# Start of the token mixing: order of the first tile's z chain and of the identity products in three engine queues

**Profile.** One profiled execution on the slowest core, in us unless ns is written; L12 is line 12 of the kernel. 1 busy time (PEld: TensorE's weight loads), 2 busy tenths in 40 slices (PEclk: granted clock), 3 DMA queues, 4 the chain that ended last, 5 costly groups with the idle time before them and its releaser, 6 DMA issues.

```text
span 582.0 us, 8919 instructions
## 1 busy us (share of the span) xinstructions
PE 567.1 (97%) x3503; PEld 474.6 (82%) x3503; DVE 264.3 (45%) x552; ACT 215.6 (37%) x521; POOL 237.9 (41%) x253
## 2 busy tenths in 40 slices
PE   6989998999999999999999999999999999999997
PEld 4767777888888888999988888888888888888885
DVE  6999978955565462674555110223101132111112
ACT  5888865634243244232554632311101111111010
POOL 7999997534424241974576645501000002000000
PEclk9999999999999999999999999999999999999999
DMA  8998011221000003210021432201000001000002
GB/s 194 268 243 262 2 56 49 67 84 36 2 2 0 2 24 122 86 41 1 2 74 37 144 109 76 69 0 73 0 1 0 2 1 51 22 0 2 0 1 73
DMA packets 10058, 33.12 MB, mean 57 GB/s; under 512 B 1424, under 2 KB 2064, under 8 KB 10000
## 3 DMA queue, kind: packets, MB, share of 16 engines
q1 hardware_dynamic: 9216, 30.58, 18.4%
q0 software_dynamic: 480, 1.57, 0.7%
q10 hardware_dynamic: 320, 0.39, 0.2%
HBM read 29.39 MB, written 3.15 MB: 56 GB/s over the span
## 4 chain that ended last, share of the span: by engine, by line
PE 86%; DVE 8%; issue 2%; POOL 1%; ACT 1%; DMA 1%; ACTq 0%; DVEq 0%
PE banks L1142 83%; DVE e_sb L921 3%; DVE pt_own L949 1%; DVE pt_prev L950 1%; PE banks L1230 1%; DMA q_in<-qT 1%; PE banks L1321 1%; DVE fold_lo L1030 1%; POOL p_sb L554 0%; POOL e_sb L540 0%; DVE u L1135 0%; PE banks L1381 0%; PE banks L1384 0%; PE banks L1178 0%; ACT e_sb L696 0%
## 5 line engine op out<-in xcount | busy, mean ns | idle before, releaser
L1123 DVE SCALAR_TENSOR_TENSOR h_lo<-banks,h_hi 128x512 fp32r<-128x512 f32 x48 | 33.2, 691 | 195.7 <-ACT h_hi L891 195.7
L891 ACT ACTIVATE h_hi<-banks 128x512 fp32r<-128x512 f32 x48 | 28.6, 596 | 205.1 <-PE banks L1142 201.3
L1142 PE MATMUL banks<-w_hi,h_hi 128*128 128x512 f32 x192 | 75.7, 394 | 0.0
L1142 PE MATMUL banks<-un_hi,w_hi 128*128 128x512 f32 x192 | 75.1, 391 | 0.0
L1142 PE MATMUL banks<-un_lo,w_hi 128*128 128x512 f32 x192 | 75.0, 391 | 0.0
L1142 PE MATMUL banks<-w_lo,h_hi 128*128 128x512 f32 x192 | 74.9, 390 | 0.0
L1142 PE MATMUL banks<-un_hi,w_lo 128*128 128x512 f32 x192 | 74.8, 390 | 0.0
L1142 PE MATMUL banks<-w_hi,h_lo 128*128 128x512 f32 x192 | 74.8, 389 | 0.0
L331 POOL TENSOR_TENSOR w_lo<-stage_mlp,w_hi 128x512 fp32r<-128x512 f32 x32 | 41.1, 1306 | 38.2 <-ACT w_hi L317 38.2
L1142 PE MATMUL banks<-tok_hi,z_hi 128*128 128x512 f32 x192 | 50.3, 343 | 1.8 <-DVE z_lo L1008 1.8
L679 POOL DMA_INDIRECT out<-u,token_of x6 | 6.0, 998 | 110.1 <-DVE u L1135 109.2
(11 more groups left out here) (167 smaller groups left out, 1187.2 us busy)
## 6 DMA issues: line engine op xcount, KB each, us to landing
stage_mlp<-w SPq DMA_DIRECT2D x16, 512.0 KB, 3.5
v_sb<-v SPq DMA_DIRECT2D x8, 576.0 KB, 20.2
stage<-w_tok SPq DMA_DIRECT2D x6, 768.0 KB, 4.3
k_in<-kT SPq DMA_DIRECT2D x14, 198.0 KB, 14.9
q_in<-qT SPq DMA_DIRECT2D x14, 192.0 KB, 15.9
stage<-dft_s SPq DMA_DIRECT2D x3, 768.0 KB, 4.5
out<-u SPq DMA_DIRECT2D x5, 256.0 KB, 2.1
stage<-w_theta SPq DMA_DIRECT2D x2, 512.0 KB, 11.9
```

What stands on the lines that cost most here:

```text
L891: nc.scalar.activation(h_hi[:, g % 3], bank[UP_BANK[g % 3]][:], ACT.Relu).then_inc(hhi_done, 1)
L1123: nc.vector.scalar_tensor_tensor(out=h_lo[:, g % 3], in0=bank[UP_BANK[g % 3]][:], scalar=0.0, in1=h_hi[:, g % 3].bitcast(F32), op0=ALU.max ...
L1142: return pe.matmul(o, lhsT, rhs, start=start, stop=stop, skip_group_check=True)
```

**Starting point.**

| | before |
|---|---|
| median of 3 runs | 584.2 us (583.08 to 585.42) |
| profiled execution | 583.75 us, span 582.0 us |
| TensorE matmul busy | 567.1 us (97%) |
| VectorE / ScalarE / GpSimd busy | 264.3 / 215.6 / 237.9 us |
| share of the ending chain on PE | 86% |
| third tile's angles begin on PE | 88.84 us |
| batch 0's identity products begin | 92.05 us |
| first `mix` begins | 96.88 us |
| granted TensorE clock, 72 to 110 us | 1.00 |

**Task.**

```python
# q, k, v: (2, 8, 768, 64); sliding window 128, 4 sink tokens
attn = softmax(mask(q @ k.T / 8)) @ v                 # (2, 8, 768, 64)
x = attn.transpose(0, 2, 1, 3).reshape(2, 768, 512)
theta = x @ w_theta                                   # stage of this case
zr, zi = x * cos(theta), x * sin(theta)
y = w_tok_r @ zr + w_tok_i @ zi                       # over tokens
u = x + y
x2 = u + relu(u @ w_ch)
u2 = x2 + real(fft2(x2))                              # over tokens and features
out = u2 + relu(norm(u2) @ w_ch1) @ w_ch2
```

**Patch.** In ScalarE's queue the first tile's sines are placed in front of the rounding of the last duo. In VectorE's queue the last step of the second tile's angle reduction (`limit`) is placed behind the first tile's z_lo. In GpSimd's queue the first tile's x sin(theta) is placed in front of the third tile's `whole_x` and the last duo's `rest_x`, and the fourth tile's `whole_x` behind the first z_lo. In TensorE's queue 12 of the 16 identity products of batch 0 are placed in front of the third tile's angles; the last 4 stay in front of the first `mix`. No operation is added or removed.

```diff
@@ -581,24 +581,30 @@
                 if sl == DUOS:
                     rest_x(sl - LAG_PV - 1)
                     whole_x(0)
-                elif sl > DUOS:
+                elif DUOS < sl < DUOS + LAG_PV:
                     rest_x(sl - LAG_PV - 1)
                 if sl == DUOS + 2:
                     whole_x(1)
 
-            whole_x(2)
             for t in range(B * NS):
                 pool.wait_ge(sines, t + 1)
                 pool.wait_ge(xtok_copied, t + 1)
+                if t == 0:
+                    pool.wait_ge(pv, DUOS)
                 if t >= 2:
                     pool.wait_ge(zlo_i, t - 1)
                 nc.gpsimd.tensor_tensor(z_f[:, t % 2, 1], x_tok[:, t % 2], sin_full[:, t % 2],
                                         ALU.mult).then_inc(zi_made, 1)
-                if t + 3 < B * NS:
+                if t == 0:
+                    whole_x(2)
+                    rest_x(DUOS - 1)
+                elif t + 3 < B * NS:
                     whole_x(t + 3)
                 pool.wait_ge(zhi_done, t + 1)
                 nc.gpsimd.tensor_tensor(z_lo[:, t % ZR, 1], z_f[:, t % 2, 1], z_hi[:, t % ZR, 1].bitcast(F32),
                                         ALU.subtract).then_inc(zlo_i, 1)
+                if t == 0:
+                    whole_x(3)
 
             for i in range(B * NH):
                 nc.gpsimd.iota(token_of[:, i:i + 1], pattern=[[0, 1]], base=i // NH * S + HALF_S - i % NH * P,
@@ -711,6 +717,11 @@
                 act.wait_ge(turns_sem, 2 * t + 1)
                 nc.scalar.activation(turns[:, t % 2], turns[:, t % 2], ACT.Copy, bias=-MAGIC).then_inc(turns_sem, 1)
 
+            def take_sines(t):
+                act.wait_ge(reduced, t + 1)
+                nc.scalar.activation(sin_half[:, t % 2], theta[:, t % 2], ACT.Sin, scale=0.5)
+                nc.scalar.activation(sin_full[:, t % 2], theta[:, t % 2], ACT.Sin).then_inc(sines, 1)
+
             def copy_xtok(t):
                 act.wait_ge(xtok_mm, t + 1)
                 if t >= 2:
@@ -735,6 +746,8 @@
                 if sl == DUOS + 2:
                     act.wait_ge(normed, DUOS)
                     whole_turns(0)
+                if sl - LAG_ROUND_X == DUOS - 1:
+                    take_sines(0)
                 if 0 <= sl - LAG_ROUND_X < DUOS:
                     round_x(sl - LAG_ROUND_X)
                 if sl == DUOS + 2:
@@ -756,9 +769,8 @@
 
             for t in range(B * NS):
                 b, s = t // NS, t % NS
-                act.wait_ge(reduced, t + 1)
-                nc.scalar.activation(sin_half[:, t % 2], theta[:, t % 2], ACT.Sin, scale=0.5)
-                nc.scalar.activation(sin_full[:, t % 2], theta[:, t % 2], ACT.Sin).then_inc(sines, 1)
+                if t:
+                    take_sines(t)
                 if t + 1 < B * NS:
                     whole_turns(t + 1)
                     copy_xtok(t + 1)
@@ -970,6 +982,10 @@
                 dve.wait_ge(reduce_step, 3 * t + 1)
                 nc.vector.scalar_tensor_tensor(out=th, in0=k, scalar=-TWO_PI_LO, in1=th,
                                                op0=ALU.mult, op1=ALU.add).then_inc(reduce_step, 1)
+
+            def limit(t):
+
+                th = theta[:, t % 2]
                 dve.wait_ge(reduce_step, 3 * t + 2)
                 nc.vector.tensor_scalar(th, th, PI_SAFE, -PI_SAFE, ALU.min, ALU.max).then_inc(reduced, 1)
 
@@ -987,6 +1003,7 @@
                 if sl == DUOS + 1:
                     split_lo(dve, first["tok"])
             reduce(0)
+            limit(0)
 
             for t in range(B * NS):
                 b, s = t // NS, t % NS
@@ -997,6 +1014,8 @@
                 nc.vector.scalar_tensor_tensor(out=h, in0=h, scalar=-2.0, in1=h, op0=ALU.mult,
                                                op1=ALU.mult).then_inc(reduce_step, 1)
                 dve.wait_ge(reduce_step, 3 * (t + 1))
+                if t == 0:
+                    dve.wait_ge(pv, DUOS)
                 if t >= 2:
                     dve.wait_ge(zhi_done, t - 1)
                     dve.wait_ge(zlo_r, t - 1)
@@ -1004,9 +1023,13 @@
                                                op0=ALU.add, op1=ALU.mult).then_inc(z_made, 1)
                 if t + 1 < B * NS:
                     reduce(t + 1)
+                    if t:
+                        limit(t + 1)
                 dve.wait_ge(zhi_done, t + 1)
                 nc.vector.tensor_tensor(z_lo[:, t % ZR, 0], z_f[:, t % 2, 0], z_hi[:, t % ZR, 0].bitcast(F32),
                                         ALU.subtract).then_inc(zlo_r, 1)
+                if t == 0:
+                    limit(1)
                 if t + 1 < NS:
                     split_lo(dve, first["tok"] + t + 1)
                 if t == B * NS - 1:
@@ -1250,17 +1273,18 @@
                 if sl == DUOS + LAG_TURN:
                     angles(1)
 
-            def begin_sums(b):
-
-                if b == 0:
+            def begin_sums(b, first_half=False):
+
+                if first_half:
                     pe.wait_ge(eye_rounded, 1)
                     pe.wait_ge(reduce_step, 1)
-                    pe.wait_ge(xtok_copied, 2)
+                    pe.wait_ge(xtok_copied, 1)
                     pe.wait_ge(unpacked, DUOS)
                 def long_part(d):
                     if b:
                         pe.wait_ge(ulo_done, U_PARTS * (b - 1) + d + 1)
                     elif d == 2:
+                        pe.wait_ge(xtok_copied, 2)
                         pe.wait_ge(reduce_step, 4)
                     for hl, x in enumerate((x_hi, x_lo)):
                         mm(bank[d][:], eye_r[:], x[b][:, d, 0:512], start=(hl == 0))
@@ -1272,12 +1296,19 @@
                         mm(bank[4 + d // 2][:, d % 2 * 256:d % 2 * 256 + 256], eye_r[:], x[b][:, d, 512:S],
                            start=(hl == 0 and d % 2 == 0))
 
-                for d in range(ND // 2 if b == 0 else ND):
-                    long_part(d)
-                for d in range(ND):
-                    short_part(d)
-                for d in range(ND // 2 if b == 0 else ND, ND):
-                    long_part(d)
+                if b:
+                    for d in range(ND):
+                        long_part(d)
+                    for d in range(ND):
+                        short_part(d)
+                elif first_half:
+                    for d in range(ND):
+                        short_part(d)
+                    for d in range(ND // 2):
+                        long_part(d)
+                else:
+                    for d in range(ND // 2, ND):
+                        long_part(d)
 
             def mix(t):
 
@@ -1296,6 +1327,8 @@
                 last.then_inc(mixed_mm, 1)
 
             for t in range(2, B * NS + 2):
+                if t == 2:
+                    begin_sums(0, True)
                 if t < B * NS:
                     angles(t)
                     turn_x(t)
```

**Outcome.** The kernel needs nearly the same time, 0.4% less.

The changed kernel takes 582.35 us (median of 16 runs, 581.20 to 583.53) against 584.47 us (median of 16 runs, 583.08 to 585.75). The ratio is 0.996, with a 95% interval from 0.995 to 0.997. That is 2.1 us less, and within 0.5%.

What follows compares the result with a forecast made beforehand. TensorE bounds the kernel; a shorter z chain and TensorE's own work, ending near 94.8 us, start the first mix at about 94.9 instead of 96.88 us: 584.2 - 1.9 = 582.3 us, range 581.0 to 584.0 us.

Steps and rivals of the forecast that it cites:

- The bound on the gain: From attention's end to the last tile, TensorE waits only 1.8 and 0.2 us; order alone saves little more than 2.0 us.
- the chance of a gain above 0.5%: Whole kernel: a gain over 2.9 us exceeds the idle time there; chance 0.08, against 0.88 for within 0.5%.
- The sines about 1.2 us sooner: ScalarE's first-tile sines, placed ahead of the last duo's rounding, ready near 88.6 us, 1.2 to 1.3 us sooner.
- The limit step counted at its full 1.39 us: VectorE's limit step, between z's rounding and z_lo, leaves the chain; with the sines up to 2.6 us, z_lo ending near 94.2.
- GpSimd's half: GpSimd's part of z_lo, with the third whole_x and last rest_x before it, expected to end at 94.5 to 95.0 us.
- TensorE's own 6.8 us: TensorE's own work before the first mix, identity products filling the 0.2 us wait, ends near 94.8 us.
- TensorE's part counted as filling a wait of 0.2 us: 1.9 us of identity products fill TensorE's 0.2 us wait for the last duo's rounding, before the third tile's angles.
- The rival, that VectorE and GpSimd would stretch each other until the third tile's `whole_x` came late: From the sines on, TensorE waits before the third tile's transposes and the mix: 585.5 us; no chance of its own given.

**Why the prediction was right, and which of its terms was not.**

The forecast was 582.3 us, 1.9 us less than before, and "within 0.5%". The measured time is 582.35 us, 2.1 us less, with a ratio of 0.996 (0.995 to 0.997). The path was the right one; that the median came out within 0.1 us is in part luck, as the terms below were off by more than that. (The prediction's own times for the first mix, 94.9 and 96.88 us, are 2.0 us apart, of which its sum took 1.9.)

**Main cause.** The change took out most of a wait of TensorE in front of the first mix. From the second tile's transposes to the first mix TensorE needed 8.86 us before and 7.14 us after, with the same work in between; the wait in front of the mix fell from 1.78 to 0.48 us, and one of 0.16 us in front of the third tile's angles went. What follows the first mix took 485.12 us before and 484.98 us after. The wait was for the first tile's z, and z came sooner because its sines did (0.61 us after the transposes began instead of 1.81 us) and because GpSimd took them up at once. With the early sines alone taken back the distance was 8.30 us, and with GpSimd's order alone taken back 8.39 us. Either undoes about 1.2 us of the 1.72 us, and two losses that add up to more than the whole gain are links of one chain: much of what the early sines win needs GpSimd's order, and the other way round. Neither was run with the other three queues as before.

**The bound on the gain: right in kind, some tenths too small.** The prediction read two waits, 1.8 and 0.2 us, in a stretch where TensorE otherwise ran back to back, and concluded that order alone could win little more than 2.0 us. With a further move that removed the last wait, the distance was 6.50 us, 2.36 us less than before. That is 0.36 us more than the bound. The starts of TensorE's instructions account for it. A listed wait begins where the record of the instruction before it ends, and records overlap in an unbroken stream. The mix started 2.17 us behind the last product in the kernel before, against 0.23 us without a wait, so the listed 1.78 us stood for 1.94 us. The third tile's angles started 0.82 us behind the transposes, where the changed kernel's next product follows after 0.42 us, so the listed 0.16 us stood for 0.40 us. Together that is 2.34 us. The bound also made the chance of a gain above 0.5% (2.9 us) small, rightly.

**The sines about 1.2 us sooner: right.** They came 1.20 us sooner relative to the transposes.

**The limit step counted at its full 1.39 us: wrong in size.** With this step put back in front of VectorE's z_lo the distance was 7.40 us instead of 7.14 us: the move is worth 0.26 us. The prediction added this step and the sooner sines up to 2.6 us for VectorE's chain. VectorE's z_lo did come 2.91 us sooner (8.81 us after the transposes before, 5.90 us now), with the squaring of the half sine 0.84 us shorter and z_lo 0.55 us longer than the sum had them. But the mix needs both halves of z_lo, and GpSimd's ended 7.05 us after them. The prediction did name GpSimd's half and put its end at 6.5 to 7.0 us after them (94.5 to 95.0 us in its clock), and used TensorE's own 6.8 us as the end. The mix then came 7.14 us after them instead of 6.88 us. TensorE's own work was not the end: it needs 6.50 us (measured where no wait is left), 0.3 us less than the prediction had. The end was GpSimd's queue: `whole_x` (the sum of x_hi and x_lo for the third tile's transposes) took 1.74 us beside VectorE (1.29 us before), `rest_x` (the last duo's x_lo) 1.20 us (0.74 us before), and both stand in front of its z_lo, which itself took 1.73 us. Moving the limit step even cost this half something: with the step put back GpSimd's z_lo ended 6.80 us after the transposes, 0.25 us sooner, because it then met the short limit step and not VectorE's z_lo. With `rest_x` moved behind z_lo the wait in front of the mix vanished, and that shows whose wait it was.

**TensorE's part counted as filling a wait of 0.2 us: too small, but right in kind.** Alone it won nothing (distance 8.84 us, ratio 1.0007, 0.9994 to 1.0021), because what is done earlier is only waited for longer. Beside the early sines it is worth 0.41 us: they push back the last duo's copy, and without it TensorE waits 0.54 us for that copy in front of the third tile's angles. Reordered work is worth something only when it fills a wait that stands on the path after the other moves.

**The rival, that VectorE and GpSimd would stretch each other until the third tile's `whole_x` came late: it did not come about.** The stretching is there, but `whole_x` ended at 91.67 us and TensorE wanted it at 92.61 us. With the early sines taken back the same wait showed in small (0.16 us). The squaring took 1.53 us in the kernel before and 0.69 us in the changed one. The starts say why: before, it started inside GpSimd's `whole_x` (89.56 to 90.85 us) and ended 0.54 us behind it; now it starts 0.05 us ahead of GpSimd's product, and it is the product that is longer (1.80 us), ending 1.16 us behind the squaring. The last section has more of this.

What stays open: the medians differ by 2.12 us, and the profiled executions by 1.86 us from the transposes on (1.72 and 0.14 us). The 95% interval goes from 1.8 to 2.9 us and holds both, so nothing has to be missing. Lapses of the clock may be part of the median's difference. Of 35 further executions of the kernel before, the 20 with a mean granted clock below 0.998 took 585.2 us and the other 15 took 584.1 us (medians); of the changed kernel's 16 executions only 3 were below 0.998, and the other 13 took 582.3 us. Between the executions at the higher clock that is 1.8 us. The two sets were not run beside each other and the mean does not say where the clock fell, so this is not shown.

**What to carry to other kernels.**

Where an engine waits for a product of two others, write down when each half is ready, and count a shortened chain only down to the next half or to the waiting engine's own work: here 1.39 us off one half were worth 0.26 us. Operations that nobody waits for yet (the limit of the next tile, the next tiles' sums, the last rest) belong behind the one that the bottleneck waits for, in every queue that the chain passes; a move in one queue pays in full only when the queue that takes its result up is moved too (here 1.2 of 1.72 us went with either). An idle time that the profile puts down to "issue" can still be a wait: compare its end with the ends of all that the instruction needs, and here one ended 0.09 us before it.

**What the runs showed of the hardware.**

VectorE and GpSimd hold each other up on float32 operations with SBUF operands. VectorE's first z_lo took 0.68 us in the kernel before, where it began after GpSimd's z_lo had ended (94.26 + 1.68 = 95.94 us against 96.15 us), and 1.78 us in the run with the second tile's limit step put back in front of it, where GpSimd's z_lo ran beside it. The Trainium skill, "GPSIMD Engine Reference", section "Specifications", says that GpSimd's SBUF interfaces are shared with VectorE and names instructions with two SBUF inputs among those that contend; the traces agree, with 0.68 against 1.78 us for an instruction of this kind. The traces also show the form of it: the two take turns. From 84 to 98.5 us in all eight kernels, an operation that starts inside one of the other engine ends a fixed time behind the end of that one, however long the overlap. For VectorE's operations on 128x512 with two SBUF inputs this is 0.54 to 0.56 us (0.68 us alone), for the limit step 0.27 to 0.29 us (0.43 us alone, the median of the 12 tiles), for GpSimd's on 128x512 1.13 to 1.17 us (1.29 us alone); one start in the last 0.1 us of the other's operation had its 0.69 us as if alone. In the changed kernel: squaring ends 88.81 us, GpSimd's product 89.97 us; VectorE's product then 90.52 us, `whole_x` 91.67 us, VectorE's second reduction step 92.23 us, `rest_x` 92.83 us, VectorE's z_lo 93.38 us, GpSimd's z_lo 94.53 us. VectorE's reduction step with one operand in PSUM is not held up: it took 0.67 to 0.69 us in all 12 tiles, beside `whole_x` too. The 1.39 us of the limit step in the kernel before were thus mostly the end of GpSimd's z_lo. So what a reordered chain takes is not given by the durations that its operations had in the old order.

A wait of 1.85 us was followed by a lower clock. In the run with TensorE's part alone TensorE idled from 95.73 to 97.58 us. The granted clock was 1.00 up to then, 0.68 from 97.5 to 100 us and 0.70 from 100 to 103 us, that is the lower level (1.2 GHz) for part of this time, and 1.00 again after; from 99 to 101 us alone it was 0.50. The next 60 products took 12.93 us in the chain of that run against 11.37 us in the kernel before, so this one lapse cost 1.56 us. In the kernel before, behind a wait of 1.78 us, the clock stayed at 1.00. One profile of each does not say how often it happens here. The mean granted clock of whole executions gives a hint: the profiled one has 0.993, which holds this lapse and one at the start (0.75 from 10 to 16 us). Means of 0.993 or less stand in 5 of 12 executions with TensorE's part alone, in 5 of 35 of the kernel before beside them, and in none of the 16 of the changed kernel. It was not expected: the prediction priced the idle time only.
